# High and low parts of w_out side by side in the products of a Strassen stage

### Which function is being tuned?

```python
def _moe2_ref(x, w_in, w_out) -> np.ndarray:
    h = x @ w_in
    g = h * (1.0 / (1.0 + np.exp(-1.702 * h)))
    return (g @ w_out).astype(np.float32)
```

### What does the change do?

Each product gets a PSUM bank of its own, two halves of 256 columns. The high and the low part of `w_out` (and of its sums) lie side by side, so that one matmul of 512 columns multiplies the activations' high part with both: high x high goes to the first half of the bank, high x low to the second. A second matmul of 256 columns adds low x high to the first half. The two halves have still to be added: ScalarE copies four banks to SBUF whole, VectorE reduces three banks to their sums, and eleven adds in four groups, spread over four steps, form the output tiles. The products have one set of banks in place of two. One load of `w_out` is issued after a wait instead of before it.

```diff
+PRODUCTS = (P1, P2, P4, P6, P7, P5, P3)
...
-        x_at = (90112, 94208, 147456, 151552, 155648, 159744, 172032, 176128)
-        y_at = (180224, 184320, 188416, 192512, 131072, 135168, 163840, 167936)
-        wraw = [at(f"wraw_{p}", [4, HD], base + o) for p, o in enumerate(x_at)]
-        wt = [at(f"wt_{p}", [4, HD], base + o) for p, o in enumerate(y_at)]
-        whi = [[at(f"whi_{p}", [4, HD], base + 24576 + 8192 * p, F32R), at(f"wthi_{p}", [4, HD], base + o, F32R)]
-               for p, o in enumerate(x_at)]
-        wlo = [[at(f"wlo_{p}", [4, HD], base + 28672 + 8192 * p, F32R), at(f"wtlo_{p}", [4, HD], base + o, F32R)]
-               for p, o in enumerate(y_at)]
+        pair_at = (90112, 147456, 155648, 172032, 180224, 188416, 131072, 163840)
+        wraw = [at(f"wraw_{p}", [4, HD], base + o) for p, o in enumerate(pair_at)]
+        wt = [at(f"wt_{p}", [4, HD], base + o + 4096) for p, o in enumerate(pair_at)]
+        wboth = [[at(f"w_{p}", [2, 4, HD], base + 24576 + 8192 * p, F32R), at(f"wt_both_{p}", [2, 4, HD], base + o, F32R)]
+                 for p, o in enumerate(pair_at)]
+        whi = [[both[:, 0] for both in two] for two in wboth]
+        wlo = [[both[:, 1] for both in two] for two in wboth]
...
-        c1 = at("c1", [HD], base + 98304)
-        c4 = at("c4", [HD], base + 99328)
-        u1 = at("u1", [HD], base + 100352)
+        half = {k: at(f"half_{k}", [2, HD], base + 98304 + 1024 * k) for k in (0, 2, 4, 6)}
+        part = {k: at(f"part_{k}", [HD], base + 106496 + 1024 * k) for k in (0, 1, 3, 5)}
+        u1, u2a, u2, u3 = [at(f"u{i}", [HD], base + 106496 + 1024 * i) for i in (2, 4, 6, 7)]
+        u3a, u4 = at("u3a", [HD], base + 209920), at("u4", [HD], base + 210944)
...
             load_wout(0)
+            sp.wait_ge(w2_done, 2)
             load_wout(1)
-            sp.wait_ge(w2_done, 2)
             load_wout(2)
             load_wout(3)
...
-                    sp.wait_ge(out_ready[j], t + 1)
+                    if t < PLAIN:
+                        sp.wait_ge(out_ready[j], t + 1)
+                    else:
+                        sp.wait_ge(sum_step, 11 * (t - PLAIN) + (7, 11)[j])
...
-            def block_product(n, which, to, opens, done=None):
+            def block_product(n, k):
 
                 t, f = divmod(n, HP)
-                a, b = which
-                hi, lo = whi[f][b // 4][:, b % 4, :], wlo[f][b // 4][:, b % 4, :]
-                parts = ((ghi[n % 4][:, a, :], hi), (ghi[n % 4][:, a, :], lo), (glo[n % 4][:, 1 + a, :], hi))
-                for i, (left, right) in enumerate(parts):
-                    last = pe.matmul(to, left, right, start=(opens and f == 0 and i == 0),
-                                     stop=(f == HP - 1 and i == 2), skip_group_check=True)
-                if done is not None and f == HP - 1:
-                    last.then_inc(done, 1)
+                a, b = PRODUCTS[k]
+                both = wboth[f][b // 4][:, :, b % 4, :]
+                if f == 0 and t > PLAIN:
+                    if k % 2 == 0:
+                        pe.wait_ge(half_stored, 4 * (t - PLAIN - 1) + k // 2 + 1)
+                    else:
+                        pe.wait_ge(part_stored, 3 * (t - PLAIN - 1) + k // 2 + 1)
+                pe.matmul(bank[:, 1 + k, :].rearrange("p (w d) -> p w d", w=2), ghi[n % 4][:, a, :], both,
+                          start=(f == 0), stop=(f == HP - 1), skip_group_check=True)
+                last = pe.matmul(bank[:, 1 + k, 0:HD], glo[n % 4][:, 1 + a, :], both[:, 0, :],
+                                 start=False, stop=(f == HP - 1), skip_group_check=True)
+                if f == HP - 1:
+                    last.then_inc(product_done, 1)
 
             def product_step(n):
 
                 t, f = divmod(n, HP)
-                s = 3 * (t % 2)
-                low, high = slice(0, HD), slice(HD, D)
-                p4 = bank[:, 7, HD * (t % 2):HD * (t % 2) + HD]
-                if f == 0:
-                    pe.wait_ge(out_ready[0], t - 1)
-                    pe.wait_ge(out_ready[1], t - 1)
                 pe.wait_ge(ghi_a, n + 1)
                 pe.wait_ge(glo_a, n + 1)
                 if t == PLAIN:
                     pe.wait_ge(wthi_ready, f + 1)
                     pe.wait_ge(wtlo_ready, f + 1)
-                if f == HP - 1:
-                    block_product(n, P4, p4, True, p4_done)
-                block_product(n, P1, bank[:, 1 + s, low], True)
-                block_product(n, P2, bank[:, 1 + s, high], False, p12_done)
-                if 0 < f < HP - 1:
-                    block_product(n, P4, p4, True)
+                for k in range(3):
+                    block_product(n, k)
                 if n + 3 < STEPS:
                     hidden(n + 3)
                 pe.wait_ge(ghi_b, n - FIRST + 1)
                 pe.wait_ge(glo_b, n - FIRST + 1)
-                block_product(n, P6, bank[:, 2 + s, low], True)
-                block_product(n, P7, bank[:, 2 + s, high], False, p67_done)
-                block_product(n, P5, bank[:, 3 + s, low], True)
-                block_product(n, P3, bank[:, 3 + s, high], False, p53_done)
-                if f == 0:
-                    if t > PLAIN:
-                        pe.wait_ge(c4_stored, t - PLAIN)
-                    block_product(n, P4, p4, True)
+                if n == FIRST:
+                    pe.wait_ge(out_ready[0], PLAIN)
+                    pe.wait_ge(out_ready[1], PLAIN)
+                for k in range(3, 7):
...
+                    block_product(n, k)
...
-            def store_p4(t):
+            def store_halves(t, k):
                 u = t - PLAIN
-                act.wait_ge(p4_done, u + 1)
+                act.wait_ge(product_done, 7 * u + k + 1)
                 if u > 0:
-                    act.wait_ge(c21_ready, u)
-                copy(c4[:], bank[:, 7, HD * (t % 2):HD * (t % 2) + HD]).then_inc(c4_stored, 1)
-
-            def store_p1(t):
-                u = t - PLAIN
-                act.wait_ge(p12_done, u + 1)
-                if u > 0:
-                    act.wait_ge(c11_ready, u)
-                    act.wait_ge(u1_ready, u)
-                copy(c1[:], bank[:, 1 + 3 * (t % 2), 0:HD]).then_inc(c1_stored, 1)
+                    act.wait_ge(sum_step, 11 * u)
+                copy(half[k][:].rearrange("p w d -> p (w d)"), bank[:, 1 + k, :]).then_inc(half_stored, 1)
...
+                if t > PLAIN and f == 2:
+                    store_halves(t - 1, 0)
+                    store_halves(t - 1, 2)
                 gate(n)
+                if t > PLAIN and f == 2:
+                    store_halves(t - 1, 4)
+                    store_halves(t - 1, 6)
                 if n > FIRST:
                     high_b(n - 1)
                 high_a(n)
-                if t > PLAIN and f == 1:
-                    store_p4(t - 1)
                 if t == PLAIN and f == 2:
                     store_out(t - 1)
-                if t > PLAIN and f == 2:
-                    store_p1(t - 1)
             high_b(STEPS - 1)
-            store_p4(NTB - 1)
-            store_p1(NTB - 1)
+            for k in (0, 2, 4, 6):
+                store_halves(NTB - 1, k)
...
-            def combine(t):
-
-                s, u = 3 * (t % 2), t - PLAIN + 1
-                low, high = slice(0, HD), slice(HD, D)
-                dve.wait_ge(c1_stored, u)
+            def store_part(t, k):
+                u = t - PLAIN
+                dve.wait_ge(product_done, 7 * u + k + 1)
+                if u > 0:
+                    dve.wait_ge(sum_step, 11 * u)
+                nc.vector.tensor_reduce(part[k][:], bank[:, 1 + k, :].rearrange("p (w d) -> p d w", w=2),
+                                        AX.X, ALU.add).then_inc(part_stored, 1)
+
+            def add(i, t, dst, one, two):
+
+                dve.wait_ge(sum_step, 11 * (t - PLAIN) + i)
+                nc.vector.tensor_tensor(dst, one, two, ALU.add).then_inc(sum_step, 1)
+
+            def combine_first(t):
+
+                u = t - PLAIN
                 dve.wait_ge(out_sent, 32 * t)
-                nc.vector.tensor_tensor(ot[:, 1, high], bank[:, 1 + s, high], c1[:], ALU.add).then_inc(c11_ready, 1)
-                dve.wait_ge(p67_done, u)
-                nc.vector.tensor_tensor(u1[:], bank[:, 2 + s, low], c1[:], ALU.add).then_inc(u1_ready, 1)
-                dve.wait_ge(u1_ready, u)
-                nc.vector.tensor_tensor(ot[:, 0, low], bank[:, 2 + s, high], u1[:], ALU.add).then_inc(u2_ready, 1)
-
-            def combine_rest(t):
-
-                s, u = 3 * (t % 2), t - PLAIN + 1
-                low, high = slice(0, HD), slice(HD, D)
-                dve.wait_ge(p53_done, u)
-                nc.vector.tensor_tensor(ot[:, 1, low], bank[:, 3 + s, low], u1[:], ALU.add).then_inc(u3_ready, 1)
-                dve.wait_ge(u2_ready, u)
-                dve.wait_ge(c4_stored, u)
-                nc.vector.tensor_tensor(ot[:, 0, high], c4[:], ot[:, 0, low], ALU.add).then_inc(c21_ready, 1)
```

(62 more changed lines are left out.)

### What did one profiled run look like?

The page is one execution under the profiler, slowest core; times in us unless marked ns, Lnnn a source line. Parts: engine busy times, 40 slices in busy tenths (PEclk is TensorE's granted clock), DMA queues, the critical chain, the costliest instruction groups (busy, mean ns, idle before and its releaser), DMA issues.

```text
span 448.9 us, 10507 instructions
## 1 busy us (share of the span) xinstructions
PE 431.5 (96%) x4344; PEld 375.4 (84%) x4344; DVE 245.7 (55%) x432; ACT 215.6 (48%) x429; POOL 245.3 (55%) x316
## 2 busy tenths in 40 slices
PE   6799999999899989999999999999999999999996
PEld 5687887888753345688899999999999999999995
DVE  1244636555263039997474746574747464646463
ACT  1133333333311127687576565656565656565651
POOL 1644434444010019970387777777776868686860
PEclk9899999999999999999999999999999999999999
DMA  8889999999999998001010101010101010101011
GB/s 300 342 319 396 422 356 426 415 413 419 311 408 412 423 414 332 1 0 47 1 49 1 47 1 49 2 47 1 49 1 47 1 49 1 47 1 48 2 48 47
DMA packets 14479, 75.18 MB, mean 167 GB/s; under 512 B 1888, under 2 KB 2016, under 8 KB 7136
## 3 DMA queue, kind: packets, MB, share of 16 engines
q1 hardware_dynamic: 14288, 74.26, 41.6%
q10 hardware_dynamic: 144, 0.25, 0.2%
HBM read 68.21 MB, written 6.29 MB: 166 GB/s over the span
## 4 chain that ended last, share of the span: by engine, by line
PE 84%; DMA 12%; DVE 2%; ACT 1%; issue 0%; SPq 0%; DVEq 0%
PE bank L822 45%; DMA ring<-in_qkv_dram 7%; PE bank L726 5%; PE bank L807 5%; PE bank L748 5%; DMA wraw<-in_w_out_dram 4%; PE bank L468 4%; PE bank L496 4%; PE bank L630 3%; PE bank L521 2%; PE bank L482 2%; PE bank L530 1%; PE bank L511 1%; PE bank L593 1%; PE bank L541 1%; PE bank L536 1%
## 5 line engine op out<-in xcount | busy, mean ns | idle before, releaser
L968 ACT ACTIVATE z<-bank 128x512 f32<-128x512 f32 x95 | 56.8, 598 | 95.7 <-PE bank L726 95.7
L882 ACT ACTIVATE ghi<-z 128x512 fp32r<-128x512 f32 (+2 forms) x177 | 93.4, 573 | 3.1 <-POOL z L440 2.5
L822 PE MATMUL bank<-wtlo,ghi 128*128 128x256 f32 x320 | 90.6, 283 | 0.0
L822 PE MATMUL bank<-wthi,ghi 128*128 128x256 f32 x320 | 90.6, 283 | 0.0
L822 PE MATMUL bank<-wthi,glo 128*128 128x256 f32 x320 | 90.6, 283 | 0.0
L1231 DVE TENSOR_TENSOR glo<-z,ghi 128x384 fp32r<-128x384 f32 x80 | 47.9, 599 | 76.5 <-POOL z L440 76.5
L437 POOL TENSOR_TENSOR z<-z 128x256 f32<-128x256 f32 x80 | 85.5, 1069 | 6.3
L435 POOL TENSOR_TENSOR z<-z 128x128 f32<-128x128 f32 x80 | 41.1, 514 | 61.8 <-ACT z L968 60.8
L1236 DVE TENSOR_TENSOR glo<-z,ghi 128x512 fp32r<-128x512 f32 x80 | 59.4, 743 | 15.6 <-ACT ghi L882 15.5
L822 PE MATMUL bank<-whi,ghi 128*128 128x256 f32 x240 | 67.9, 283 | 0.0
L822 PE MATMUL bank<-wlo,ghi 128*128 128x256 f32 x240 | 67.9, 283 | 0.0
(11 more groups left out here) (145 smaller groups left out, 682.1 us busy)
## 6 DMA issues: line engine op xcount, KB each, us to landing
ring<-in_qkv_dram SPq DMA_DIRECT2D x23, 1024.0 KB, 7.9
w1a<-in_w_dram SPq DMA_DIRECT2D x16, 1024.0 KB, 9.7
w<-in_w_dram SPq DMA_DIRECT2D x14, 1024.0 KB, 10.1
out_dram<-ot SPq DMA_DIRECT2D x24, 256.0 KB, 2.3
win<-in_w_in_dram SPq DMA_DIRECT2D x4, 1024.0 KB, 15.1
wraw<-in_w_out_dram SPq DMA_DIRECT2D x8, 512.0 KB, 16.4
w<-in_w_dram SPq DMA_DIRECT2D x4, 512.0 KB, 10.6
ring<-in_qkv_dram SPq DMA_DIRECT2D x2, 512.0 KB, 6.1
```

The costliest lines, as they stand in the source:

```text
L822: last = pe.matmul(to, left, right, start=(opens and f == 0 and i == 0), stop=(f == HP - 1 and i == 2), skip_group_check=True)
L882: return nc.scalar.activation(dst, src, ACT.Copy)
L968: nc.scalar.activation(z[n % 4][:, 0:4, :].rearrange("p a t -> p (a t)"), bank[:, 0, :], ACT.Gelu_apprx_sigmoid).then_inc(gated, 1)
```

### How fast was the old version?

| what | before |
|---|---|
| median of three (lowest, highest) | 450.99 us (449.49, 450.99) |
| the profiled execution, its own time | 450.89 us |
| the span of its trace | 448.9 us |
| granted TensorE clock, mean (1 is full) | 0.995 |
| busy: PE, PEld, DVE, ACT, POOL | 96%, 84%, 55%, 48%, 55% |
| share of the chain that ended last: PE, DMA, DVE, ACT | 84%, 12%, 2%, 1% |
| PE matmuls of the products (L822) in that chain | 45% |
| low parts of the sums, DVE (L1231, 128x384; L1236, 128x512), mean | 599 ns, 743 ns |
| sums on POOL (L437, 128x256; L435 and L440, 128x128), mean | 1069 ns, 514 ns, 478 ns |

### What did the forecast say?

The prediction took PE to bound the kernel from the third block on. It summed 450.99 - 6.1 (wide matmul) + 3.9 (uncovered end) + 0.3 (edge stalls) to 449.1 and predicted 449.0 us, range 446.0 to 452.8.

### What happened to the run time?

The kernel now needs 3.4% more time.

The changed kernel takes 466.32 us (462.69 to 468.96, four runs) against 450.48 us before (four runs). The ratio estimated from all these runs is 1.0335, with a 95% interval of 1.0293 to 1.0377; the two medians alone divide to 1.035. The prediction was 449.0 us with a range of 446.0 to 452.8, so it missed on the slow side. The profiled execution took 465.50 us, with a span of 463.7 us.

The account below looks back on a forecast made before the run.

Parts of the forecast that it names:

- half a microsecond: At block edges: stores are placed so each single bank should be empty 0.5 us or more before the next block's product.
- Stalls at the edges: At the edges of blocks: small stalls, adding 0.3 us in all.
- the strongest way to the other side: In each block: VectorE overloaded, buffers run out, PE waits 0.6 us, ending at 455 us; slower by over 0.5% had 0.17.
- A step sized at 2.94 us of work in 2.7: VectorE per product step: three adds at 0.53 us, low parts of 0.60 and 0.74 us, where a step lasts 2.7.
- The saving of the wide matmul: In the product steps: each product falls from 0.360 to 0.349 us, 560 times, saving 6.1 us on the path.
- The end: After the last matmul: a 0.6 us copy and eleven dependent adds 0.45 us apart, nothing covering them; 3.9 us given back.

### Why was the prediction wrong?

The main cause of the measured outcome, 466.32 us against 450.48, is that the change moved the stage's limit from PE to VectorE at the edges of blocks (the two steps at the passage from one block of 256 rows to the next), and made PE wait there: 9.2 us over nine edges, the largest part of the 14.8 us by which the span of the trace grew. A single set of banks means that PE may not write a bank until VectorE or ScalarE has emptied it. VectorE's queue is in order, and the reductions that empty three of the banks stood in it behind low parts (VectorE's part of splitting the tiles) that wait for GpSimd and ScalarE, and behind a backlog of adds, which took 0.62 us on average beside GpSimd's sums and 0.42 without them. Both have to go: with the adds cut to 16 columns alone two steps at an edge still took 3.04 and 3.28 us (3.21 and 3.27 in the changed kernel, 2.71 in a usual step); with the reductions moved up alone the wait moved to the low parts, and the kernel took 464.61 us; with both, and an early copy of the last plain tiles, which alone left the edges as they were, every step behind the first took 2.67 us and the kernel, with 15/16 of its adds left out, 447.73 us. With all adds in full, the reductions moved up and the copy early, but GpSimd's sums replaced by fills, which read nothing, every step took 2.71 us and the kernel 451.92 us; that run shortens GpSimd's own work as well, so how much of the backlog is stretching and how much is waiting for the sums stays open.

Point by point:

- That each bank would be empty half a microsecond before the next block's product needs it was wrong, and this is the step that failed. The prediction gives no working for the half microsecond; it would take a VectorE that is nearly free when a product finishes. In one block the second product's last matmul ended at 272.17 us, but its reduction began at 274.03 and PE could write the bank again only at 274.77: VectorE was still at a low part of 1.22 us, then waited 0.46 us for GpSimd, then did the next low part. Stalls at the edges were put at 0.3 us in all; they measured 9.2.
- The prediction did name half of this as the strongest way to the other side: more work on VectorE than a step has time for, 0.6 us of waiting in each block and 455 us. The load was right and its size too small: 1.05 us an edge. What it didn't name is the place of the reductions in the queue, without which shorter adds gave only 1.1 us at nine edges. It also expected GpSimd's sums to slow down, and these went only from 2.06 to 2.10 us a step. It went by adds of 0.53 us and low parts of 0.60 and 0.74 us, as they were before; under the new load the adds took 0.62 us on average and the low parts 0.74 and 0.94. A step sized at 2.94 us of work in 2.7 should have been carried further, into the queue behind it.
- The wait at the first product step was not seen at all, though it stands in the diff: the fourth and the fifth product go to banks that the last plain block still holds, so PE waits for that block's copies. VectorE's came last: it began at 228.92 us, behind a low part that waited 1.25 us for GpSimd's sums, though the last plain matmul had started at 224.55. This cost 4.8 us, 3.5 of waiting and 1.35 at the lower clock after it (granted 0.51); with the copies put first, the stretch fell from 7.53 to 3.09 us.
- The saving of the wide matmul was put at 6.1 us, from 0.229 us for 512 columns and 0.120 for 256. In the changed kernel the pairs stood 0.354 us apart instead of 0.349, and the saving over 80 steps of 2.713 instead of 2.76 us was 3.7 us. With the wide matmul taken apart into narrow ones again, the step went back to 2.76 us, which confirms the measured saving.
- The end was right: 3.9 us were forecast for the copy and the eleven adds after the last matmul, and 3.7 measured. The last of the timeline shows the adds 0.46 us apart:

```profile
455.26 0.28 PE L824 MATMUL bank<-w,glo 128*128 128x256 f32 x1
...
456.72 0.43 DVE L1239 TENSOR_TENSOR u<-part,part 128x256 f32<-128x256 f32 x1
457.18 1.35 DVE L1239 TENSOR_TENSOR u<-half,u 128x256 f32<-128x256 f32 x3
...
460.86 0.42 DVE L1239 TENSOR_TENSOR ot<-half,u3a 128x256 f32<-128x256 f32 x1
```

Without any of the waits, then, the change is worth little as it stands: the end gives back the 3.7 us that the steps save, and the run with every wait gone and the full end, which leaves out GpSimd's sums, took 451.92 us, 1.0040 times the kernel before. The late copy and the place of the reductions could be mended in the code with the adds and the sums left whole; those two edits together, without a third, were not run. With the reductions moved up alone 8.4 us stayed at the edges, so little of the backlog should go with them.

The Trainium skill's page "SBUF — State Buffer", section "Who interferes with whom", says that a VectorE instruction with two SBUF inputs contends with a GpSimd instruction that reads SBUF, and not with one that only writes it. The runs agree: in blocks with sums single adds took 0.42 to 0.96 us, beside fills all of them 0.42 to 0.43; and VectorE's reductions, which read a bank, took 0.68 to 0.69 us with sums and with fills. So the change also moved adds into the contention: by copying banks to SBUF it gave all eleven two SBUF inputs, where before only one of seven had them.

### What carries over to other kernels?

Before a buffer is made single, follow the queue of the engine that has to empty it, instruction by instruction, and not only the time at which its contents are ready: in an in-order queue a drain stands behind every wait that was issued before it. Size the load of that engine with durations from the busiest stretch of the profile, and even those can be too small: VectorE's low parts, unchanged in shape, went from 599 and 743 to 741 and 938 ns when its load beside GpSimd rose. Ask of each operation where its inputs lie. And look at the seam between two phases that divide the same banks differently: there a copy that nobody waited for before can stand behind the wrong work.

### What did the runs show of the hardware?

The pair of matmuls had two speeds at the same granted clock of 1.00. In the changed kernel the usual steps, and in the run with fills in place of GpSimd's sums all of them, lasted 2.713 us, 0.354 us a pair. In the run with early copy, adds of 16 columns and moved reductions together they lasted 2.667 us behind the first, 0.347 us a pair, which would have made the saving 7.4 us and not 3.7. In the run with the early copy alone the step was 2.67 us in the first product block and a part of the second, and 2.71 after a wait of PE there. What sets the one or the other isn't shown; a switch came after a wait of PE, and then held for several steps or more. Usual steps of narrow matmuls lasted 2.76 us throughout.

An add of 16 columns took 0.18 us alone and up to 0.65 us on average at one place beside GpSimd's sums (in the run with early copy, adds of 16 columns and moved reductions), more than a full add of 256 columns takes alone, 0.42 us. One such add with the sum that was running when it began:

```profile
258.55 0.77 POOL L434 TENSOR_TENSOR z<-z 128x256 f32<-128x256 f32 x1
258.75 0.60 DVE L1239 TENSOR_TENSOR u<-part,u 128x16 f32<-128x16 f32 x1
```

In the two runs with short adds, each of the 117 that began while a sum was running ended 27 to 36 ns after that sum. So beside a sum in progress a short VectorE operation with both inputs in SBUF took what was left of the sum, and its own size hardly counted.
